# Hashing pair 0 alone ahead of the first score tile, pairs 1 and 2 behind the second, in an attention and mixture-of-experts kernel

**Trace summary.** How to read it: one execution, slowest core, us unless ns; L and a number is a source line. 1 busy time by engine, 2 the same in 40 slices (tenths; PEclk the granted TensorE clock), 3 DMA queues, 4 the chain that set the end, 5 groups by cost and what they waited for, 6 DMA issues and landing times.

```text
span 718.8 us, 11826 instructions
## 1 busy us (share of the span) xinstructions
PE 698.0 (97%) x3830; PEld 579.7 (81%) x3830; DVE 431.0 (60%) x820; ACT 326.1 (45%) x640; POOL 264.8 (37%) x269
## 2 busy tenths in 40 slices
PE   6999999999999999999999999999999999999993
PEld 2788889889999987888888888888885788888882
DVE  4999989899998864558446645544485611333110
ACT  2777878777888741223212222122253323442221
POOL 4766677666776820035006301700001212121211
PEclk9999999999999999999999999999998999999998
DMA  9823211232250110003001100010163641011111
GB/s 306 242 57 99 66 57 56 56 100 67 56 173 1 59 60 1 0 1 118 0 1 58 58 0 0 1 60 0 59 210 112 209 144 60 30 43 33 46 44 48
DMA packets 22304, 50.14 MB, mean 70 GB/s; under 512 B 3304, under 2 KB 5736, under 8 KB 22248
## 3 DMA queue, kind: packets, MB, share of 16 engines
q1 hardware_dynamic: 19264, 41.27, 18.1%
q0 software_dynamic: 2480, 7.87, 3.5%
q10 hardware_dynamic: 504, 0.29, 0.1%
HBM read 43.12 MB, written 6.55 MB: 69 GB/s over the span
## 4 chain that ended last, share of the span: by engine, by line
PE 93%; DVE 4%; ACT 1%; issue 1%; DMA 0%; DVEq 0%; POOL 0%; POOLq 0%
PE ps L1491 9%; PE ps L1514 9%; PE ps L1700 6%; PE ps L1702 6%; PE ps L1701 6%; PE ps L1664 6%; PE ps L1666 6%; PE ps L1665 6%; PE ps L1528 5%; PE ps L1529 5%; PE ps L1794 3%; PE ps L1796 3%; PE ps L1761 3%; PE ps L1795 3%; PE ps L1763 3%; PE ps L1762 3%
## 5 line engine op out<-in xcount | busy, mean ns | idle before, releaser
L1033 DVE TENSOR_TENSOR pt_lo<-ps,pt_hi 128x384 fp32r<-128x384 f32 x192 | 100.4, 551 | 14.5 <-ACT pt_hi L752 11.8
L752 ACT ACTIVATE pt_hi<-ps 128x384 fp32r<-128x384 f32 x192 | 87.8, 498 | 46.6 <-PE ps L1514 28.0
L805 ACT ACTIVATE relu<-ps 128x512 f32<-128x512 f32 x48 | 28.7, 598 | 175.6 <-PE ps L1666 175.6
L1514 PE MATMUL ps<-cst,probs 128*128 128x128 f32 x576 | 90.4, 274 | 0.9 <-DVE pt_lo L1033 0.7
L1024 DVE TENSOR_REDUCE neg_max<-ps 128x1 f32<-128x768 f32 x96 | 90.9, 947 | 0.0
L741 ACT ACTIVATE probs<-ps,neg_max 128x768 f32<-128x768 f32 x96 | 87.1, 907 | 4.5 <-DVE neg_max L1024 4.1
L1217 DVE TENSOR_TENSOR sq<-relu 128x512 f32<-128x512 f32 x48 | 36.4, 759 | 71.6 <-ACT relu L805 71.2
L1514 PEld LDWEIGHTS ps<-cst,probs 128*128 128x128 f32 x576 | 69.4, 144 | 10.0 <-issue 4.9
L1664 PE MATMUL ps<-xt_hi,wi_hi 128*128 128x512 f32 x192 | 75.8, 395 | 0.0
L1700 PE MATMUL ps<-wo_hi,g_hi 128*128 128x512 f32 x192 | 74.9, 390 | 0.6 <-DVE xt_lo L1107 0.6
L1666 PE MATMUL ps<-xt_hi,wi_lo 128*128 128x512 f32 x192 | 74.8, 390 | 0.0
(11 more groups left out here) (206 smaller groups left out, 1469.9 us busy)
## 6 DMA issues: line engine op xcount, KB each, us to landing
w_raw<-w SPq DMA_DIRECT2D x16, 512.0 KB, 4.5
raw_k<-kT SPq DMA_DIRECT2D x30, 192.0 KB, 3.3
raw_q<-qT SPq DMA_DIRECT2D x30, 192.0 KB, 3.5
wi_raw<-w_in SPq DMA_DIRECT2D x4, 1024.0 KB, 5.0
wo_raw<-w_out SPq DMA_DIRECT2D x4, 1024.0 KB, 5.2
pair_raw<-kT SPq DMA_DIRECT2D x8, 384.0 KB, 9.9
pair_raw<-qT SPq DMA_DIRECT2D x8, 384.0 KB, 8.4
raw_v<-v SPq DMA_DIRECT2D x16, 192.0 KB, 2.4
```

The costliest lines, as they stand in the source:

```text
L1033: nc.vector.tensor_tensor(pt_lo[c % 2][sl], unit(tt, h).rearrange("p (k q) -> p k q", k=3), pt_hi[c % 2][sl].bitcast(F32), ALU.subtract).t ...
L1514: last_mm = nc.tensor.transpose(unit(tt, h)[:, P * u:P * u + P], probs[tt % 2][:, P * kt:P * kt + P], ident)
```

**Old kernel.**

| What | Value |
|---|---|
| Time, median of 3 | 717.69 us (716.94 to 722.59) |
| Profiled execution: its own time, its span | 720.91 us, 718.8 us |
| TensorE (PE), share of the span | 97% |
| VectorE (DVE), ScalarE (ACT), GpSimd (POOL) | 60%, 45%, 37% |
| Granted TensorE clock of the core | 0.99 of 2.4 GHz |
| Granted clock, 4 to 60 us, in every stretch | 1.00 |
| DMA engines, 4 to 32 us | busy all the time, 197 to 409 GB/s |
| First hash matmul starts, ended by the load of the projection | 4.11 us |
| First, second and third score tile start | 15.46, 16.23, 18.70 us |
| First transposes (L1514) start | 19.49 us |
| VectorE busy, 20 to 32 us | 12.00 us of 12.00 |

**Computes.**

```python
def _attn_ref(q, k, v, proj):
    ...
    q_bits = (np.einsum('bhsd,dk->bhsk', q, proj) > 0)
    k_bits = (np.einsum('bhsd,dk->bhsk', k, proj) > 0)
    ...
    mask = q_bucket[:, :, :, None] == k_bucket[:, :, None, :]
    scores = scale * np.matmul(q, k.transpose(0, 1, 3, 2))
    scores = np.where(mask, scores, -1000000000.0)
    scores = scores - np.max(scores, axis=-1, keepdims=True)
    attn = np.exp(scores)
    attn = attn / (np.sum(attn, axis=-1, keepdims=True) + 1e-09)
    return np.matmul(attn, v)
```

**Modification.** Only pair 0 is hashed ahead of the first score tile, on 32 partitions. Its bits, and the masks from them, are made there. The operand halves of head 0 on partitions 64 to 127 are now written from `pair_raw` on partitions 0 to 63, so that the separate load of that half (`load_half(0)`) is gone, as are the waits of the loading engine for it. ScalarE, GpSimd and VectorE share the splitting in another way. After the first two score tiles, `second_hash` projects pairs 0, 1 and 2 into other columns of `banks`, and `second_bits` takes their signs behind VectorE's second row maximum; the first transposes wait for all six of those bit operations. Pairs 1 and 2 are loaded in the order q, k.

```diff
--- before.py
+++ after.py
@@ -303,6 +303,8 @@
         first_split = sem("first_split")
         first_qa = sem("first_qa")
         first_kb = sem("first_kb")
+        first_proj = sem("first_proj")
+        first_bits_done = sem("first_bits_done")
         k_rows = sem("k_rows")
         q_rows0 = sem("q_rows0")
         q_rows1 = sem("q_rows1")
@@ -441,8 +443,7 @@
 
             for c in (1, 0):
                 load_pairs(c, 0)
-            load_half(0)
-            for c in (1, 0):
+            for c in range(2):
                 for n in range(1, STRIPS):
                     load_pairs(c, n)
             load_v(0, 0, True)
@@ -456,9 +457,6 @@
                              (mid_sb[:, :, :], mod_id), (mb_sb[:, :, :], mod_bias)):
                 sp.dma_start(dst, src).then_inc(late_in, 16)
 
-            sp.wait_ge(first_split, 1)
-            sp.wait_ge(first_kb, 1)
-            sp.wait_ge(first_qa, 3)
             load_head(1, 0)
             load_v(1, 0, False)
             sp.wait_ge(qk_split, 7)
@@ -552,7 +550,7 @@
 
             def split_qk(i, z):
 
-                pool.wait_ge(raw_in[z], i * 64 + 32)
+                pool.wait_ge(raw_in[z], i * 64 + 32 * z)
                 pool.wait_ge(scores_done, i * TILES_PER_PAIR + (QT * (z + 1) - TILES_PER_PAIR))
                 m, n = half(z, True), half(z, False)
                 done = i * 12 + (6 * z - 5)
@@ -562,14 +560,11 @@
 
             def split_first():
 
-                n = half(0, False)
-                pool.wait_ge(raw_in[0], 32)
-                copied(qb[0][n, :], raw_q[0][n, :], SCALE, first_qa, 1)
-                copied(q_scaled[n, :], raw_q[0][n, :], SCALE, first_qa, 2)
-                hold()
-                G.tensor_tensor(qa[0][n, :], q_scaled[n, :], qb[0][n, :].bitcast(F32),
-                                ALU.subtract).then_inc(first_qa, 1)
-                pool.wait_ge(first_qa, 3)
+                m = half(0, True)
+                pool.wait_ge(pairs_in[PIECES], 16)
+                copied(ka[0][m, :], pair_raw[m, 1, 0, :], 1.0, first_qa, 1)
+                pool.wait_ge(pairs_in[0], 16)
+                copied(qa[0][m, :], pair_raw[m, 0, 0, :], SCALE, first_qa, 2)
 
             def split_second():
 
@@ -717,12 +712,10 @@
                 nc.scalar.activation(dst, src, ACT.Copy, scale=scale).then_inc(first_split, 1)
 
             m, n = half(0, True), half(0, False)
-            act.wait_ge(raw_in[0], 32)
-            split_first(ka[0][n, :], raw_k[0][n, :], 1.0)
             act.wait_ge(pairs_in[PIECES], 16)
-            split_first(ka[0][m, :], pair_raw[m, 1, 0, :], 1.0)
+            split_first(ka[0][n, :], pair_raw[m, 1, 0, :], 1.0)
             act.wait_ge(pairs_in[0], 16)
-            split_first(qa[0][m, :], pair_raw[m, 0, 0, :], SCALE)
+            split_first(qb[0][n, :], pair_raw[m, 0, 0, :], SCALE)
             act.wait_ge(popc_known, 1)
             for u in range(3):
                 act.wait_ge(masks_turned, 4 + u)
@@ -990,9 +983,19 @@
             def first_bits(c):
 
                 for u in range(3):
-                    v_.wait_ge(proj_done, 4 - 2 * c - (u < 2))
-                    col = 1024 * c + MASK_W * u
-                    keep_bits(0, 3 * c + u, banks[0:STRIP * STRIPS, col:col + MASK_W])
+                    v_.wait_ge(first_proj, 4 - 2 * c - (u < 2))
+                    col = MASK_W * u
+                    nc.vector.tensor_scalar(bits[0:STRIP, 0, c, col:col + MASK_W],
+                                            banks[0:STRIP, 1024 * c + col:1024 * c + col + MASK_W], 0.0, None,
+                                            ALU.is_gt).then_inc(first_bits_done, 1)
+
+            def second_bits():
+
+                for c in range(2):
+                    for u in range(3):
+                        v_.wait_ge(proj_done, 2 * c + 2 - (u < 2))
+                        col = 2048 + 1024 * c + MASK_W * u
+                        keep_bits(0, 3 * c + u, banks[0:STRIP * STRIPS, col:col + MASK_W])
 
             def stage_mask(m, part, dst, src):
 
@@ -1055,6 +1058,8 @@
                 for tt in range(TILES_PER_PAIR):
                     if tt < TILES_PER_PAIR - 1:
                         tile_max(i, tt + 1, first, last_)
+                        if first and tt == 0:
+                            second_bits()
                     elif not last_:
                         tile_max(i + 1, 0, False, False)
                     if tt > 0:
@@ -1076,11 +1081,8 @@
                             invert(i - 1, c + CHUNKS_PER_PAIR)
 
 
-            n = half(0, False)
-            v_.wait_ge(raw_in[0], 32)
-            v_.wait_ge(first_split, 1)
-            nc.vector.tensor_tensor(kb[0][n, :], raw_k[0][n, :], ka[0][n, :].bitcast(F32),
-                                    ALU.subtract).then_inc(first_kb, 1)
+            m, n = half(0, True), half(0, False)
+
             def first_k_rows(z):
 
                 part = half(z, True)
@@ -1088,9 +1090,15 @@
                                         ALU.mult).then_inc(k_rows, 1)
 
             first_bits(1)
+            v_.wait_ge(first_qa, 1)
+            nc.vector.tensor_tensor(kb[0][n, :], pair_raw[m, 1, 0, :], ka[0][m, :].bitcast(F32),
+                                    ALU.subtract).then_inc(first_kb, 1)
+            first_bits(0)
             v_.wait_ge(masks_turned, 3)
             first_k_rows(0)
-            first_bits(0)
+            v_.wait_ge(first_qa, 2)
+            nc.vector.scalar_tensor_tensor(qa[0][n, :], pair_raw[m, 0, 0, :], SCALE, qa[0][m, :].bitcast(F32),
+                                           ALU.mult, ALU.subtract).then_inc(first_kb, 1)
             for u in range(3):
                 v_.wait_ge(masks_turned, 4 + u)
                 stage_mask(u, half(1, True), qb[1], first_mask(u)).then_inc(q_rows1, 1)
@@ -1423,17 +1431,15 @@
             def first_masks(c):
                 pe.wait_ge(patt_in, 16 * STRIPS)
                 for u in range(3):
-                    pe.wait_ge(bits_done, 4 - 3 * c + u)
-                    masks(0, 3 * c + u, first_mask(3 * c + u)).then_inc(masks_turned, 1)
+                    pe.wait_ge(first_bits_done, 4 - 3 * c + u)
+                    mm(first_mask(3 * c + u), patt[0:STRIP, 0, :], bits[0:STRIP, 0, c, MASK_W * u:MASK_W * u + MASK_W],
+                       start=True, stop=True).then_inc(masks_turned, 1)
 
             def hash_pair(c, j, lo, hi, dst):
 
                 t = j % STRIPS
                 pe.wait_ge(pairs_in[PIECES * c + j], 16)
                 return mm(dst[STRIP * t:STRIP * t + STRIP, :], projb[:, :], pair_raw[:, c, j, lo:hi], start=True, stop=True)
-
-            def first_hash(c, j, lo, hi):
-                return hash_pair(c, j, lo, hi, banks[:, 1024 * c + lo:1024 * c + hi])
 
             def hash_piece(g, m, dst):
 
@@ -1445,13 +1451,17 @@
             pe.wait_ge(projb_in, 16)
             for c in (1, 0):
                 for lo, hi in ((0, 512), (512, SEQ)):
-                    first_hash(c, 0, lo, hi)
+                    hash_pair(c, 0, lo, hi, banks[:, 1024 * c + lo:1024 * c + hi]).then_inc(first_proj, 1)
             for c in (1, 0):
-                for lo, hi in ((0, 512), (512, SEQ)):
-                    for j in range(1, STRIPS):
-                        last_mm = first_hash(c, j, lo, hi)
-                    last_mm.then_inc(proj_done, 1)
                 first_masks(c)
+
+            def second_hash():
+
+                for c in range(2):
+                    for lo, hi in ((0, 512), (512, SEQ)):
+                        for j in range(STRIPS):
+                            last_mm = hash_pair(c, j, lo, hi, banks[:, 2048 + 1024 * c + lo:2048 + 1024 * c + hi])
+                        last_mm.then_inc(proj_done, 1)
 
             def turn_back(i, c, z):
 
@@ -1473,9 +1483,9 @@
                 if j == 0:
 
                     if first and z == 0:
-                        pe.wait_ge(first_split, 3)
-                        pe.wait_ge(first_kb, 1)
-                        pe.wait_ge(first_qa, 3)
+                        pe.wait_ge(first_split, 2)
+                        pe.wait_ge(first_qa, 2)
+                        pe.wait_ge(first_kb, 2)
                         pe.wait_ge(k_rows, 1)
                         pe.wait_ge(q_rows0, 3)
                     elif first:
@@ -1504,6 +1514,8 @@
                 last_mm.then_inc(scores_done, 1)
 
             def turn_probs(i, tt, h, first):
+                if first and tt == 0 and h == 0:
+                    pe.wait_ge(bits_done, MASK_UNITS)
                 if h == 0:
                     pe.wait_ge(exp_done, i * TILES_PER_PAIR + (tt + 1))
 
@@ -1565,7 +1577,9 @@
             scores(0, 1, True, False)
 
             pe.wait_ge(k_rows, 2)
+            pe.wait_ge(q_rows0, 3)
             pe.wait_ge(q_rows1, 3)
+            second_hash()
             pe.wait_ge(ident_in, 16)
             pair(0, True, False)
             for i in range(1, PAIRS - 1):
```

**Predicted.** VectorE was taken to bind in front: its chain ends at 17.8 instead of 19.80 us, a 1.9 us ceiling; less 0.4, the remaining 1.5 is carried by TensorE to 716.2 us, range 714.6 to 718.5.

**Outcome.** The edit hardly moved the run time (-0.34%).

| | before | changed |
|---|---|---|
| Time, median (range), 20 executions each | 717.43 us (715.4 to 722.6) | 714.99 us (713.43 to 717.32) |
| Ratio to before | | 0.9966, 95% interval 0.9953 to 0.9979 |
| Profiled execution: its own time, its span | 720.91 us, 718.8 us | 717.06 us, 715.2 us |
| First, second, third score tile start | 15.46, 16.23, 18.70 us | 11.71, 13.12, 17.44 us |
| Staging of the first mask of pair 1 starts | 19.80 us | 18.58 us |

The changed kernel is 2.4 us faster by the medians (by the interval 1.5 to 3.4), against 1.5 forecast; 714.99 lies inside the stated range.

The account below looks back on a forecast made before the run.

Parts of the forecast that it names:

- 1.5 forecast: Whole kernel: 1.5 us remaining of a 1.9 us ceiling in front, carried by TensorE to the end, giving 716.2 us.
- The order of VectorE's work: Front: VectorE's operations in new order after pair 0's q matmul at 8.38; first score tile 11.4, last bits 17.8 us.
- the second hash starts at 13.8 and takes 3.0, so TensorE is not later: Behind the first two score tiles: TensorE hashes all three pairs from 13.8 to 16.8 us, not delaying VectorE.
- the 17.8 that the chain gave without allowance: Front: VectorE's chain ends at 17.8 us instead of the stream's start at 19.80; 1.9 us is the ceiling.
- the 0.4 taken off for hand-overs: Front: 0.4 us subtracted from the 1.9 us ceiling for hand-overs and a late pattern load.
- The loss that was named: TensorE, waiting near 11 us, drops to first-pass pace; two score tiles and 6 us hash end near 20.5; 718.7 us.
- three pairs take as long as two: Second hash: three pairs may take the 1.48 us per tensor that pairs 1 and 2 took, side by side on strips.

**Why the prediction was right.**

**The main cause.** The hash of pairs 1 and 2 no longer stands ahead of the first score tile. VectorE's q bits (the signs of pair 0's hashed q) start at 8.52 us instead of 13.19. The steady stream of pair 0, which begins with VectorE's staging of the next pair's first mask and keeps VectorE and then TensorE full, starts at 18.58 instead of 19.80. With the hash of all three pairs put back in front and the rest of the change kept, it started at 22.05, and the kernel took 1.0014 (0.9989 to 1.0038) of the time before. So it is the deferred hash that shortens the front. It is not the whole gain, as the last paragraph shows.

**The order of VectorE's work was the right path.** The forecast chained VectorE's own operations from the end of pair 0's q hash: first score tile at 11.4, row maxima from 13.8. They came at 11.71 and 13.80. The durations read before the change carried over: 1.07, 0.99, 0.95, 1.30, 1.03, 1.82 and twice 1.08 us. (The forecast's terms add up to 17.7 for the end of the last bits, not 17.8; that changes nothing.)

**TensorE was later than forecast, and the sum caught it only in an allowance.** The step "the second hash starts at 13.8 and takes 3.0, so TensorE is not later" failed in its start: 14.54. TensorE's granted clock falls to 0.50 from about 11.6 to 15.0, behind a gap of 1.8 us with only the sparse masks ahead of it, and the two score tiles take 2.8 us, not 1.6. In an execution at full clock, of the changed kernel with two dropped loads put back, the hash started at 13.77 and the stream at 17.62, close to the 17.8 that the chain gave without allowance. So the half clock costs 0.96 us by these two executions, and the 0.4 taken off for hand-overs was too little for it: in front 1.22 us came, not 1.5. With eight hash passes that nobody reads put into the gap the clock stayed at 1.00, and the mean clock was above 0.995 in 7 of 12 executions instead of none of 32. The time, 714.40 us, ratio 0.9959 (0.9937 to 0.9981), is not clear of that of the changed kernel, 0.9966. The gap alone does not settle the clock: the execution at full clock had the same gap. The Trainium skill, "TensorE: Matmul & The Clock Gate", section "What's actually happening", says that recent activity sets the array's clock to one of two levels; the two levels and the effect of the added passes agree with it.

**The loss that was named came in part.** The forecast priced a drop to half pace that lasts to the end of the hash at 718.7 us (a time outside its own range, and 0.3 more than its count of a stream at 20.5 gives). The drop came, but ended at 15.0, and part of it was covered, because VectorE had k rows and two row maxima to do meanwhile: 3.4 us at half pace are 1.7 us of TensorE's work, and the stream lost 0.96.

**Hashing pair 0 twice is nearly free.** The forecast let three pairs take as long as two. Pieces of 256 columns took 0.62 us with four passes (two pairs) and 0.63 with six (three): the strips run side by side.

**The loads were no part of it that can be seen.** With 0.38 MB of loads put back, the ratio was 0.9968 (0.9948 to 0.9987), and the hash waited for none.

**It is carried to the end.** With the second hash done twice the stream started 2.45 us later and the weight load at 324 us 2.34 later, and the ratio rose from 0.9966 to 1.0006. From the start of the stream to that load it took 305.05 to 305.40 us in all 14 profiles.

**What made the gain larger than forecast was in no step of the forecast, and is in part open.** The front gives 1.24 us by three profiles of before and two of the changed kernel, less than the 1.5 forecast; the medians differ by 2.4, and even the lower bound is 1.5. That 714.99 us lies in the range, 0.4 from its lower end, is owed to this rest too. About 0.5 us of it is shown, behind the front: from the weight load at 324 us to the last store it takes 382.4 and 382.5 us in the two profiles of before without half clock there, and 381.9 to 382.0 in all nine such profiles of the changed kernel and its variants. That includes the one with the whole hash back in front, so it comes from something else in the change. The largest part, 0.33 us, is GpSimd's last store by a list of rows, which follows its releaser sooner in the changed program; the twelve stores ahead of it follow in 0.9 us or 1.25 in both programs. The last store is issued 1.22 us after the end of its scaling in the second profile of before, and 0.89 in the second of the changed kernel, although these instructions are the same:

```profile
705.45 0.69 ACT L905 ACTIVATE y_slot<-ps,list_f 128x512 f32<-128x512 f32 x1 [5.43 <-PE ps L1796]
707.36 1.02 POOL L694 DMA_INDIRECT out<-y_slot,put_now  x1 [2.30 <-issue]
```

```profile
704.10 0.69 ACT L898 ACTIVATE y_slot<-ps,list_f 128x512 f32<-128x512 f32 x1 [5.43 <-PE ps L1810]
705.68 1.02 POOL L689 DMA_INDIRECT out<-y_slot,put_now  x1 [1.50 <-ACT y_slot L898]
```

The last store is thus 1.68 us earlier in these two profiles, both at full clock from 535 to 545 us. Why GpSimd issues it sooner was not tried. The remaining 0.7 us may be chance: behind the last store it takes 5.8 to 8.1 us to the end over the 14 profiles, and 6.0 to 8.1 in the kernel before alone; half clock in the routing stage (535 to 545 us) costs 3.2 us in some executions of both; and 98 other executions of before have a median of 717.04 us, 0.4 below the 717.43 here.

**What to carry to other kernels.**

Where one engine strings small operations in front of a steady stage, list its work in the new order by the durations of the old trace: up to the row maxima that gave each start to about 0.3 us here. Then ask of TensorE not only whether it has time, but whether the waits that the change opens leave it at full clock; eight hash passes that nobody reads, put into a gap, kept it there, though the time gained by them isn't shown. Before work is moved to GpSimd, see what VectorE does at that moment, and which wait ends next: here GpSimd was done at 10.09 us, and ScalarE's q rows held the first score tile to 11.67. And where a measured gain is larger than the stage that was changed can give, compare the stages behind it too, to the last store and the end of the span.

**What was not expected of the hardware.**

- TensorE's granted clock fell to 0.50 for about 3.4 us behind a gap of 1.78 us with little work ahead of it, in both profiles of the changed kernel. The same gap left it at 1.00 with the two loads put back, and a gap of 1.59 us behind two full score tiles left it at 1.00 in all three of before. The fall need not come at the gap: with the remainder of q on GpSimd it came 1.5 us after the first score tile had started.
- VectorE and GpSimd shut each other out where both subtract two operands from SBUF. VectorE's took 2.56 us instead of 0.95 when GpSimd's began first (7.40 and 7.45 us); GpSimd's took 2.43 instead of 1.80 when VectorE's began first. Moved apart, they took 0.95 and 1.80. The Trainium skill, "GPSIMD Engine Reference", section "1. Specifications", names contention of the two for operations with two SBUF inputs; the trace agrees and gives the size.
- A bf16 pass of 32 input rows on strip 0 hardly overlapped the fp32 passes on strips 1 and 2, though fp32 passes on all three do: the second hash grew from 2.97 to 4.3 us with less work in it.
- From the end of the scaling to GpSimd's last store by a list of rows it took 1.22 us in all three profiles of before and 0.89 or 0.90 us in all eleven of the changed program and its variants, at instructions that are the same. The cause is open.
